# Attention, soft mixture and routed mixture in one kernel: steps before the first layer reordered, two transfers split, clock-keeping added ahead of the loop

## The edit

- ahead of the first layer: the last transposition of `A` goes to another PSUM bank and waits no more for the copy of the one before; the last logits are issued ahead of the logits of the reads; row maxima of 28 tiles are taken earlier, and the subtraction for the combine weights goes from VectorE to GpSimd; the exponentials of `dsp` are made in three parts, the read rows first; the products with `x2` are issued ahead of those for `U` instead of behind the first half of them; `keep_clock` is cut from 8 to 2 and from 18 to 5 transposes; the sums for the combine weights move behind the slot inputs.
- the last unit of `v1` is loaded in two transfers (three quarters, one quarter), and the first matrix of `v2` in two halves; the first tile waits for each part where it uses it.
- ahead of the loop: 16 transposes before the last unit, 4 and 6 around the first hidden values; VectorE takes the first tile's sums in another order.

```diff
+            def load_last():
+                wait_used(e, last_user(NU - 1))
+                rows = v1[NE - 1].rearrange("(p c) n -> p (c n)", p=P)
+                to, most = slot(SLOT[NU - 1]), F * (CD - 1)
+                e.dma_start(to[:, 0:most], rows[:, 0:most]).then_inc(w_in[SLOT[NU - 1]], 16)
+                e.dma_start(to[:, most:UNIT], rows[:, most:UNIT]).then_inc(last_in, 16)
...
-            for u in range(11, NU):
+            for u in range(11, NU - 1):
                 load_w(u)
+            load_last()
...
-                e.dma_start(slot(i).rearrange("p (c n) -> p c n", c=CF),
-                            v2[bass.ds(ex, 1), :, :].rearrange("o (c p) n -> p (o c) n", p=P)).then_inc(v2_in[i], 16)
+                if i == 0:
+                    e.dma_start(to[:, 0:4, :], rows[:, 0:4, :]).then_inc(v2_half, 16)
+                    e.dma_start(to[:, 4:CF, :], rows[:, 4:CF, :]).then_inc(v2_in[0], 16)
+                else:
+                    e.dma_start(to, rows).then_inc(v2_in[i], 16)
...
@@ gpsimd
+            for f, (a, b) in enumerate(((0, FIRST), (FIRST, NT))):
+                e.wait_ge(csub_step, f + 1)
+                e.tensor_tensor(comb[:, a:b, :], lg[:, a:b, :], st1[:, a:b].unsqueeze(2).to_broadcast([P, b - a, NS]),
+                                ALU.subtract).then_inc(comb_less, 1)
...
@@ tensor
-                if m >= 1:
+                if m == 2 * NB - 1:
+                    e.wait_ge(sub_done, 2 * NB)
+                elif m >= 1:
                     e.wait_ge(at_copied, m)
...
+                to = pR if m == 2 * NB - 1 else pT
...
+                if last:
+                    logits_across(k - 3)
                 if k == STEPS - 1:
                     read_logits()
-                if last:
-                    logits_across(k - 3)
...
-            keep_clock(8)
+            keep_clock(2)
...
-            keep_clock(18)
+            keep_clock(5)
+            e.wait_ge(x2_copied, 2)
+            e.wait_ge(dsp_ready, 1)
+            for h in range(2):
+                for g in range(G):
+                    mm = e.matmul(pI[g][32 * h:32 * h + 32, 0:P], dsp[:, NB * J + h, :], x2[h][:, P * g:P * g + P],
+                                  start=True, stop=False, skip_group_check=True)
+            mm.then_inc(x2_used, 1)
...
-                e.wait_ge(dsp_ready, f + 1)
+                e.wait_ge(dsp_ready, f + 2)
...
-                if f == 0:
-                    for h in range(2):
-                        for g in range(G):
-                            mm = e.matmul(pI[g][32 * h:32 * h + 32, 0:P], dsp[:, NB * J + h, :],
-                                          x2[h][:, P * g:P * g + P], start=False, stop=False,
-                                          skip_group_check=True)
-                    mm.then_inc(x2_used, 1)
...
                 for c in range(CD):
+                    if ex == NE - 1 and c == CD - 1:
+                        e.wait_ge(last_in, 16)
...
             for ex in range(NE):
+                if ex == NE - 1:
+                    keep_clock(16, pL)
                 hidden_weights(ex)
...
-                e.wait_ge(v2_ready, at + 1)
+                if isinstance(t, int) and t == 0:
+                    e.wait_ge(v2_half, 16)
+                else:
+                    e.wait_ge(v2_ready, at + 1)
                 product(z_b, a11[q], kept(0, 0))
+                if isinstance(t, int) and t == 0:
+                    e.wait_ge(v2_in[0], 16)
...
             turn_c(0, 0)
+            keep_clock(4, pL)
             hidden(0, 0)
+            keep_clock(6, pL)
             run_tiles(e, step, live)
...
@@ scalar
-            for f in range(2):
+            for f, (a, b) in enumerate(THIRD):
                 e.wait_ge(dsub_done, f + 1)
-                e.activation(dsp[:, HALF[f]:HALF[f + 1], :], dsp[:, HALF[f]:HALF[f + 1], :], ACT.Exp)\
-                 .then_inc(dsp_ready, 1)
-            e.wait_ge(csub_step, 4)
+                e.activation(dsp[:, a:b, :], dsp[:, a:b, :], ACT.Exp).then_inc(dsp_ready, 1)
+            e.wait_ge(comb_less, 2)
             e.activation(comb, comb, ACT.Exp).then_inc(cexp_done, 1)
...
@@ vector
+                        if m == 2 * NB - 2:
+                            e.wait_ge(lg_copied, NB - 1)
+                            e.tensor_reduce(st1[:, 0:FIRST], lg[:, 0:FIRST, :], AX, ALU.max).then_inc(csub_step, 1)
...
-            for k in range(2):
-                right_sum(0, 0, k, b)
+            right_sum(0, 0, 0, b)
             for k in range(2):
                 left_sum(0, 0, k)
+            right_sum(0, 0, 1, b)
...
-HALF = [0, NB * J // 2, NT]
+THIRD = [(NB * J, NT), (0, NB * J // 2), (NB * J // 2, NB * J)]
```

More of the change, by code:

```diff
@@ L209, in build @@
         w_in, w_used = [sem(f"w_in{q}") for q in range(NE + 3)], sem("w_used")
+        last_in, v2_half = sem("last_in"), sem("v2_half")
         v2_in, v2_ready = [sem(f"v2_in{q}") for q in range(NE)], sem("v2_ready")
@@ L230, in build @@
                                                        sem("comb_ready"))
+        comb_less = sem("comb_less")
         u_psum, u_copied, u_copied_v = sem("u_psum"), sem("u_copied"), sem("u_copied_v")
@@ L249, in build @@
                                                        sem("sidx_ready"))
-        table_out, row_zero, g_psum = sem("table_out"), sem("row_zero"), sem("g_psum")
+        table_out, g_psum = sem("table_out"), sem("g_psum")
         row_in = [sem(f"row_in{q}") for q in range(4)]
@@ L255, in build @@
         from_copied, to_copied = sem("from_copied"), sem("to_copied")
-        turns, gathers, scatters = sem("turns"), sem("gathers"), sem("scatters")
+        turns = sem("turns")
         y_out = [sem("y_out0"), sem("y_out1")]
@@ L422, in _ @@
                     e.sem_inc(v2_ready, 1)
-                e.dma_start(slot(i).rearrange("p (c n) -> p c n", c=CF),
-                            v2[bass.ds(ex, 1), :, :].rearrange("o (c p) n -> p (o c) n", p=P)).then_inc(v2_in[i], 16)
+                to = slot(i).rearrange("p (c n) -> p c n", c=CF)
+                rows = v2[bass.ds(ex, 1), :, :].rearrange("o (c p) n -> p (o c) n", p=P)
+                if i == 0:
[3 more added lines that the diff above has]
+                    e.dma_start(to, rows).then_inc(v2_in[i], 16)
                 if i == 1:
@@ L500, in _ @@
             e.wait_ge(comb_ready, 1)
-            e.wait_ge(dsub_done, 2)
+            e.wait_ge(dsub_done, 3)
             e.wait_ge(x2_psum, 2)
@@ L523, in gather @@
                 at_least(e, from_copied, t, q, 1, -1)
-                e.sem_inc(gathers, 1)
+                e.sem_inc(turns, 1)
                 for d in range(2):
@@ L540, in scatter @@
                 at_least(e, sums, t, q, 4, 4)
-                e.sem_inc(scatters, 1)
+                e.sem_inc(turns, 1)
                 e.indirect_dma_start(out, bass.IndirectOffsetOnAxis(ap=rows_to[:, 2 * q + d:2 * q + d + 1], axis=0),
@@ L647, in turn_a @@
                     e.wait_ge(lg_copied, b)
+                to = pR if m == 2 * NB - 1 else pT
                 for j in range(J):
-                    mm = e.transpose(pT[:, P * j:P * j + P], A[:, J * b + j, P * i:P * i + P], ident[:, :])
+                    mm = e.transpose(to[:, P * j:P * j + P], A[:, J * b + j, P * i:P * i + P], ident[:, :])
                 mm.then_inc(at_psum, 1)
@@ L766, in _ @@
                 e.wait_ge(u_copied if f == 0 else u_copied_v, 1)
-                if f == 0:
-                    e.wait_ge(x2_copied, 2)
                 for i in range(2):
@@ L782, in _ @@
                                           state_n[32 * g:32 * g + 32, 4 * f + q, D * i:D * i + D],
-                                          start=(f == 0 and i == 0), stop=(f == 1 and i == 1),
+                                          start=(f == 0 and i == 0 and q >= 2), stop=(f == 1 and i == 1),
                                           skip_group_check=True)
-                if f == 0:
-                    for h in range(2):
-                        for g in range(G):
-                            mm = e.matmul(pI[g][32 * h:32 * h + 32, 0:P], dsp[:, NB * J + h, :],
-                                          x2[h][:, P * g:P * g + P], start=False, stop=False,
-                                          skip_group_check=True)
-                    mm.then_inc(x2_used, 1)
             mm.then_inc(si_psum, 1)
@@ L1013, in _ @@
                         e.wait_ge(lgt_psum, b)
-                    e.activation(aT[1], pT[:, :].rearrange("p (j s) -> p j s", j=J), ACT.Copy).then_inc(at_copied, 1)
+                    e.activation(aT[1], (pR if b == NB - 1 else pT)[:, :].rearrange("p (j s) -> p j s", j=J), ACT.Copy)\
+                     .then_inc(at_copied, 1)
                 if 0 <= k - 2 < NB:
@@ L1218, in _ @@
                      .then_inc(cm_ready_1, 1)
[L1219 to L1223, removed]
                     e.wait_ge(rl_psum, 1)
@@ L1256, in _ @@
```

(20 more changed lines are left out.)

## The computation

```python
def _attn_ref(x, state):
    scale = 1.0 / np.sqrt(D)
    scores = scale * np.matmul(x, state.transpose(0, 1, 3, 2))
    a = softmax(scores, axis=-1)                  # max taken off, 1e-9 added to the sum
    xread = np.matmul(a, state)
    scores2 = scale * np.matmul(state, x.transpose(0, 1, 3, 2))
    sread = np.matmul(softmax(scores2, axis=-1), x)
    return np.concatenate([xread, sread], axis=2)

def _moe_ref(x, phi, w1, w2):                     # 8 experts of 4 slots
    logits = x @ phi
    d = softmax(logits, axis=0)
    slot_input = (d.T @ x).reshape(E, S_per_e, D)
    for e in range(E):
        slot_out[e] = np.maximum(slot_input[e] @ w1[e], 0.0) @ w2[e]
    c = softmax(logits, axis=1)
    return c @ slot_out.reshape(n_slots, D)

def _moe2_ref(x, w_gate, w_output_gate, w1, w2):  # one expert for each row
    logits = x @ w_gate
    e_idx = np.argmax(logits, axis=1)
    gate_w = softmax(logits)[np.arange(N), e_idx]
    eom = 1.0 / (1.0 + np.exp(-(x @ w_output_gate)))
    for e in range(E):
        mask = e_idx == e
        ye = np.maximum(x[mask] @ w1[e], 0.0) @ w2[e]
        out[mask] = gate_w[mask, None] * eom[mask, e, None] * ye
```

## Baseline

| what | value |
|---|---|
| time, median of 3 runs | 432.18 us (429.48 to 434.12) |
| time of the profiled execution | 430.02 us |
| its span in the trace | 428.1 us |
| TensorE, matmuls busy | 394.9 us (92%) |
| VectorE busy | 262.2 us (61%) |
| ScalarE busy | 136.8 us (32%) |
| GpSimd busy | 146.9 us (34%) |
| chain that ended last | TensorE 79%, DMA 12%, VectorE 3%, issue 2%, ScalarE 2% |
| rate of the DMA, span slices 11 to 16 (107 to 171 us) | 432, 429, 429, 424, 428, 388 GB/s |
| granted clock of TensorE, mean of the span | 0.968 of full |

### Profiler output for the unedited kernel

How to read it: one execution, slowest core, us unless ns; L and a number is a source line. 1 busy time by engine, 2 the same in 40 slices (tenths; PEclk the granted TensorE clock), 3 DMA queues, 4 the chain that set the end, 5 groups by cost and what they waited for, 6 DMA issues and landing times.

```text
span 428.1 us, 10006 instructions
## 1 busy us (share of the span) xinstructions
PE 394.9 (92%) x3625; PEld 302.9 (71%) x3626; DVE 262.2 (61%) x486; ACT 136.8 (32%) x306; POOL 146.9 (34%) x167
## 2 busy tenths in 40 slices
PE   7899997799898964799999999999999999999994
PEld 6678775663326531588888888888888888888883
DVE  1599999750101880687866678666876668666731
ACT  4799987311002100221222212222132222222120
POOL 3264633032000005105533354535534365334321
PEclk9999999999899868699999999999999999999998
DMA  8999997999999999667766411001110011102110
GB/s 275 362 327 390 395 235 262 359 353 367 432 429 429 424 428 388 236 225 278 266 237 226 151 52 49 28 28 52 52 49 28 28 52 49 51 5 52 52 50 7
DMA packets 31794, 87.32 MB, mean 204 GB/s; under 512 B 6220, under 2 KB 14988, under 8 KB 29708
## 3 DMA queue, kind: packets, MB, share of 16 engines
q1 hardware_dynamic: 27580, 76.66, 48.5%
q0 software_dynamic: 4032, 9.55, 6.6%
q10 hardware_dynamic: 144, 0.59, 0.3%
HBM read 77.27 MB, written 10.04 MB: 204 GB/s over the span
## 4 chain that ended last, share of the span: by engine, by line
PE 79%; DMA 12%; DVE 3%; issue 2%; ACT 2%; SPq 0%; POOL 0%; DVEq 0%; POOLq 0%
PE bank L928 52%; DMA parts<-in_moe_w 10%; PE hid L922 5%; PE hid L820 3%; PE hid L608 3%; DMA arena<-in_x 2%; PE bank L632 2%; PE bank L638 2%; PE bank L838 2%; PE bank L649 1%; PE hid L621 1%; PE bank L671 1%; PE bank L597 1%; PE bank L914 1%; PE bank L871 1%
## 5 line engine op out<-in xcount | busy, mean ns | idle before, releaser
L542 POOL DMA_INDIRECT out<-z,rows_to x36 | 50.2, 1394 | 125.9 <-DVE z L1473 110.9
L928 PE MATMUL bank<-parts,z 128*128 128x256 f32 x360 | 82.1, 379 | 0.0
L1123 ACT ACTIVATE z<-bank 128x256 f32<-128x256 f32 x72 | 27.7, 384 | 144.5 <-PE bank L928 144.5
L928 PEld LDWEIGHTS bank<-parts,z 128*128 128x128 f32 x360 | 67.1, 190 | 8.4
L928 PE MATMUL bank<-arena,extra 128*128 x288 | 68.2, 392 | 0.9 <-ACT extra L1115 0.9
L928 PEld LDWEIGHTS bank<-arena,extra 128*128 128x128 f32 x288 | 56.0, 197 | 10.4 <-issue 1.3
L1473 DVE TENSOR_TENSOR z<-z,bank 128x256 f32<-128x256 f32 x72 | 30.0, 417 | 46.7 <-ACT z L1123 29.6
L928 PE MATMUL bank<-parts,extra 128*128 128x256 f32 x216 | 51.0, 379 | 0.0
L515 POOL DMA_INDIRECT z<-token_rows,rows_from x32 | 40.6, 1269 | 18.8 <-POOL rows_from L522 12.5
L928 PEld LDWEIGHTS bank<-parts,extra 128*128 128x128 f32 x216 | 41.0, 190 | 5.6
L928 PE MATMUL bank<-arena,z 128*128 x144 | 35.8, 391 | 0.0
(11 more groups left out here) (234 smaller groups left out, 538.5 us busy)
## 6 DMA issues: line engine op xcount, KB each, us to landing
arena<-in_moe_w SPq DMA_DIRECT2D x18, 2048.0 KB, 13.5
arena<-in_moe_w SPq DMA_DIRECT2D x28, 512.0 KB, 8.6
parts<-in_moe_w SPq DMA_DIRECT2D x6, 2048.0 KB, 13.2
arena<-in_x SPq DMA_DIRECT2D x6, 1024.0 KB, 8.9
extra<-in_moe_w SPq DMA_DIRECT2D x4, 512.0 KB, 11.8
arena<-in_x SPq DMA_DIRECT2D x2, 512.0 KB, 5.4
parts<-in_x SPq DMA_DIRECT2D x1, 1024.0 KB, 13.3
token_rows<-z ACTq DMA_DIRECT2D x1, 578.0 KB
```

The costliest lines, as they stand in the source:

```text
L542: e.indirect_dma_start(out, bass.IndirectOffsetOnAxis(ap=rows_to[:, 2 * q + d:2 * q + d + 1], axis=0), ysb[q][d], None, bounds_check=last_ ...
L928: mm = e.matmul(to, left[:, c, :], right(c), start=(c == 0 and not add), stop=(c == 3), skip_group_check=True)
L1123: e.activation((y11, y12, y22, y21)[k], z_out[1 - q], ACT.Copy).then_inc(copies, 1)
```

## Forecast, written ahead of the run

The prediction took the weight stream, not TensorE, to bound the kernel where the change acts. Its terms, 1.8 + 2.7 + 2.7 = 7.2 us, took 432.2 to 425.0 us, range 420.5 to 429.5.

## Timing with the edit

Change in run time: -1.2%.

The changed kernel took 424.86 us (median of 4 runs, 423.33 to 425.15) beside 430.83 us for the kernel before; the ratio is 0.9879, with a 95% interval of 0.9838 to 0.992. Timed again later it took 424.59 us (6 runs, 423.31 to 425.02) beside 429.83 us, ratio 0.9875 (0.984 to 0.991). So the change makes the kernel 1.2% faster, by 5.2 to 6.0 us. The three runs from which the 432.18 us came lay high: over 57 later runs the kernel before has a median of 430.1 us.

The account below looks back on a forecast made before the run.

Parts of the forecast that it names:

- What bounds the kernel: Between attention and first layer: weight stream binds, not TensorE; saved time counts only where transfers start sooner, the two units awaiting U.
- The steps ahead of the first layer (the front): Between attention and first layer: the two units waiting for U start about 2 us sooner, counted as 1.8 us saved.
- The split last unit: Behind the stream: the last unit's 3.51 us at half clock become the last-landing quarter, 0.5 to 0.9 us; 2.7 us saved.
- The clock ahead of the loop: Loop's first two products: 6.76 us at half clock become 3.45 if added turns hold the clock; 2.7 of 3.3 us counted.
- The sum: Whole kernel: 1.8 + 2.7 + 2.7 = 7.2 us saved, so 432.2 becomes 425.0 us.
- The strongest way to the other side: Before the first layer: cut turns drop the clock, 9 us of matmuls double, about 437 us; slower by over 1%: 0.05.

## Review

### Why the prediction was right

**The main cause.** The kernel became 5.2 to 6.0 us faster (430.1 to about 424.7 us). The largest part is the shorter way to the product U: with everything ahead of the first layer put back, the changed kernel took 427.97 us, 3.3 us more. It is worth that because the buffers of two weight units hold an operand of U and can't be refilled before U is done, and the weight stream bounds the kernel from there to its loop. Two delays by 28 transposes show which step counts: ahead of the first layer alone they left the changed kernel at 425.14 us, 0.5 us slower and within the spread; ahead of U, and so of the first layer too, they cost 4.1 us, 428.71 us, with the DMA down to 74 GB/s behind it. At the medians the split transfers add 1.7 us (426.26 us without them) and the transposes ahead of the loop about 1 us (425.68 us without them); neither is clear of the noise by itself.

**What bounds the kernel: right.** The forecast said that time saved there counts only as far as it lets transfers start sooner, and that only the two units behind U would. The two delays bear out both.

**The steps ahead of the first layer (the front): right mechanism, size too small.** Forecast were 1.8 us, from U 2 us sooner. At full clock U began 8.9 to 9.2 us after the start of the last batch's transposition of `A`, where it had been 10.3, so only 1.1 to 1.4 us sooner. The rest of the 2 us went into a pause. In the five traces of the new steps at full clock and without a delay ahead of U, TensorE stood still for 0.52 to 0.85 us in the middle of the logits of the reads, which still run ahead of the last transposition of logits; here in the changed kernel (start us, us; L713 are the read logits, L685 is that transposition):

```profile
79.28 0.45 PE L713 MATMUL bank<-phi_sb,z 128*32 128x32 f32 x28
80.58 0.51 PE L713 MATMUL bank<-phi_sb,z 128*32 128x32 f32 x36 [0.85 <-issue]
81.01 0.33 PE L685 MATMUL bank<-ident,lgT 128*128 128x128 f32 x1
```

With its own pause taken off, U comes 8.4 us after `A` in all five, 1.9 us sooner than before, which is what was forecast; the trace before has no such pause. What held TensorE there isn't settled.

In time the front gave more than the 1.8 us that were counted, and this term is the one that was mis-sized: 3.3 us when it was taken away, and 2.3 to 2.8 us at like clock when it was put alone into the kernel before (0.8 us at the plain median, 429.34 us). The count of one us for each us of U holds within the noise: the 28 transposes ahead of U took 3.05 us, U began 3.6 to 3.8 us later in that trace, and the cost was 4.1 us, 3.6 of them beyond that of the late first layer. An estimate from these, 1.1 to 1.4 us for U and 0.5 us for the first layer, which began 3.0 us sooner, gives 1.6 to 1.9 us; the rest, some 0.4 to 1.7 us, isn't settled. A candidate is the clock behind 80 us: it fell to half there in two of four traces with the old steps ahead of U, with U 12.2 us after `A`, and in one of seven with the new steps, with U 12.0 us after `A`. Eleven traces don't establish that the new steps make the fall rarer.

**The split last unit: right, but over-sized.** Forecast were 2.7 us, the last unit's 3.51 less the quarter that lands last. It gave 1.7 (426.26 us without it, 424.59 with it). Behind the last quarter's landing the trace has what was forecast: the weights of the last four matmuls (eight records) load at 168.68 us, after a wait of 0.60 us for that transfer, and the unit ends at 169.32 us, 0.64 us later.

```profile
168.68 0.16 PEld L894 LDWEIGHTS hid<-parts,extra 128*32 128x32 f32 x8 [0.60 <-DMA parts<-in_moe_w]
```

The step that failed is the 3.51 us that this was set against. They were a unit at half clock; with the added transposes and no split the last unit takes 1.93 us. So 1.6 of the 2.7 us go away with the held clock alone, and were not the split's to give in this kernel. Against 1.93 us the split last unit saves 1.3 us, near the 1.7 that were measured. The run without the splits took the halves of the first second-layer matrix away too. They do matter in the changed kernel: its first product began at 172.94 us, 1.25 us before the whole matrix had landed (174.19 us).

**The clock ahead of the loop: right mechanism, wrong size.** Forecast were 2.7 of the 3.3 us between half and full clock. In the traces the first two products take 3.7 us with the transposes, and 6.76 and 5.71 without. But the time without them is only 1 us longer, for two reasons. First, the clock falls there in some executions only: the kernel with the front alone ran these products in 3.72 us with no transpose added. Over 57 runs of the kernel before, the mean granted clock lay between 0.960 and 0.990, and the 22 runs below 0.975 had a median of 432.4 us, the other 35 one of 429.4 us; with the transposes added to it all ten lay between 0.982 and 0.987. The trace that the forecast read was one of an execution with the clock at half there, and its loss was taken for that of every run. Second, part of the gain turned into a new wait: in the changed kernel VectorE is busy without a break that its rows show from 172.26 to 188.0 us with the sums of the first two tiles, and TensorE waits 0.45 us for it ahead of the second tile's first products (at 187.23 us). These are VectorE's first rows there (start us, us):

```profile
172.26 1.23 DVE L1466 TENSOR_TENSOR parts<-arena 128x1024 f32 x1 [0.27 <-issue]
173.40 0.68 DVE L1483 SCALAR_TENSOR_TENSOR extra<-hid,extra 128x512 f32<-128x512 f32 x1
174.12 0.69 DVE L1487 TENSOR_TENSOR z<-extra 128x512 f32<-128x512 f32 x1
174.73 1.22 DVE L1471 TENSOR_TENSOR parts<-arena,parts 128x1024 f32<-128x1024 f32 x1
175.86 1.22 DVE L1473 TENSOR_TENSOR parts<-arena 128x1024 f32 x1
...
178.20 1.22 DVE L1476 TENSOR_TENSOR parts<-arena,parts 128x1024 f32<-128x1024 f32 x1
```

The second sum over weights (L1471) needs the second half of the matrix. The chain of waits names that transfer, but it had landed at 174.19 us, and VectorE was busy with L1487 until 174.81 us: the sums are paced by VectorE's own work, not by the transfer. The Trainium skill, in "TensorE: Matmul & The Clock Gate", section "Part 1: The HAM clock gate", says that the number of matmuls that meet the low clock varies from run to run of the same kernel; the spread of the mean clock above is in line with that.

**The sum: right by cancelling.** 7.2 us were forecast and 5.2 to 6.0 came. The parts were 1.8, 2.7 and 2.7 against 3.3, 1.7 and 1.0. The predicted 425.0 us met the measured 424.86 so closely because it also started from 432.18 us, some 2 us above the kernel's median over many runs. That closeness is luck.

**The strongest way to the other side** was that the shorter clock-keeping lets the clock fall ahead of the first layer and makes its matmuls take twice as long, for 437 us. The fall came in one trace of the changed kernel, from 80 to 87 us, but it ended more than 8 us before the first layer, whose matmuls ran at full clock. It cost 2.8 us on the way to U (12.0 against 9.2 us after the last batch of `A`). From that batch to the first product of the loop it was 98.1 us, against 96.3 in the other trace, so 1.8 us of it came through so far; the execution took 424.70 us all the same. The forecast's 9 us for the first layer were also too few: its matmuls are busy for 14.2 us in the trace before.

### What to carry to other kernels

Where a stream of weights bounds a stretch, look for the step whose end lets the next buffer be refilled while the queue is running empty, and shorten the way to that step alone; the step behind it may have slack. A delay of known length, put ahead of one step and then ahead of the other, tells the two apart better than any trace of the changed kernel. Where two changes remove the same time, here a held clock and a split at the last unit, count it once, in the kernel that has both. Before a loss at half clock is counted in full, look at the clock of every timed run: one profile shows one execution, and here it showed a loss that the median run had only in part.

### What was not expected of the hardware

- The same program meets the clock's fall in some executions and not in others, and that alone moves it by 3 us of 430 (432.4 against 429.4 us at the median, split at a mean clock of 0.975).
- At 80 us the clock fell to half though TensorE was not idle ahead of it: it worked in short pieces, busy for 0.93 and 0.96 us of the 2 us before the fall in the two traces shown. The kernel with U late was busy for 0.93 us of the 2 us from 80 us on, and kept the full clock.
- TensorE stood still for 1.85 us in a row of 32 small matmuls (64 records) with no wait that the profile shows, at 22.5 us of the traced execution after, and for 0.52 to 1.33 us in the logits of the reads in all seven traces of the new steps, with 28 of 64 records done each time. Of the four traces of the old steps two have a pause there, of 0.44 and 0.46 us, and they are the two whose clock fell, less than 1 us behind the pause; with the new steps the clock fell behind a pause of 1.07 us and not behind one of 1.33. What held TensorE, and whether the pause has to do with the clock, is not settled.
- In the trace after, the stream moves 423 to 431 GB/s from 95 to 159 us and 364 to 386 GB/s from 162 to 172 us, where the rows of 34 elements are gathered. Whether the gathers slow it was not tried.
